# Re-ordering four places of a one-core attention and mixture-of-experts kernel: gate loads, GpSimd's weight subtraction, a low half, warming

## The edit

ScalarE issues the loads of the second and third part of the output gate behind the first tile's exponentials, no longer ahead of them, and the SP queue no longer waits for the rows of `mrow` ahead of the second tile's loads. GpSimd's subtraction of a weight piece is done in two halves, with the masks of the next tile and a wait for VectorE's decay of the state (`decayed`) in between. In the first group, the low half of `g` for slot 2 is made ahead of that slot's other VectorE work, and the first expert's chunks come one slot later. Four warming products stand behind the gate products, two fewer ahead of the first rows (16 for 18). VectorE splits two raw weight pieces of the second expert and GpSimd four (three and three before); GpSimd issues 7 gathers of rows ahead of its pieces, and not 8.

```diff
-RAW_DVE = 3
+RAW_DVE = 2
-WARM_RANKS, WARM_ROWS, WARM_FIRST = 8, 18, 3
+WARM_LOGITS, WARM_RANKS, WARM_ROWS, WARM_FIRST = 4, 8, 16, 3
# SP queue
-            sp.wait_ge(mrow_in, 32)
             load_tile(1)
# GpSimd
-            def split_piece(hi, lo, src):
+            def split_piece(hi, lo, src, half):
...
+                w = lo.shape[-1] // 2
+                cols = slice(half * w, (half + 1) * w)
+                pool.wait_ge(piece_hi, n_split + 1)
+                ins = pool.tensor_tensor(lo[:, cols], src[:, cols], hi[:, cols].bitcast(F32), ALU.subtract)
+                if half == 1:
+                    ins.then_inc(piece_lo, 1)
...
             for t in range(1, TILES):
                 pool.wait_ge(xtile_done, t)
-                mish_split(t - 1)
+                mish_split(t - 1, 0)
                 if t < TILES - 1:
                     mask_exps(t + 1)
-                    if (t + 1) % CHUNKS != CHUNKS - 1:
-                        weigh_k(t + 1)
-            mish_split(TILES - 1)
+                if t % CHUNKS != CHUNKS - 1:
+                    pool.wait_ge(decayed, updates(t))
+                mish_split(t - 1, 1)
+                if t < TILES - 1 and (t + 1) % CHUNKS != CHUNKS - 1:
+                    weigh_k(t + 1)
+            mish_split(TILES - 1, 0)
+            mish_split(TILES - 1, 1)
...
-            for b in range(8):
+            for b in range(7):
                 load_rows(b)
# ScalarE
-            act.wait_ge(mrow_in, 32)
-            for c in range(1, 3):
-                load_ogate(c)
...
             exps_of(0)
+            act.wait_ge(mrow_in, 32)
+            for c in range(1, 3):
+                load_ogate(c)
             open_gate(0)
# VectorE, slot of the middle layer (ScalarE's and VectorE's chunks of the first expert: first_hi, first_lo
# of chunk m - 2 from slot 2 on, before: of chunk m - 1 from slot 1 on)
+                def part_lo():
+                    dve.wait_ge(hi_done, s - 1)
+                    if not (first and m < 4):
+                        dve.wait_ge(y_made, s - 3)
+                    dve.tensor_tensor(g_lo[b][:], g_buf[b][:], g_hi[b][:].bitcast(F32), ALU.subtract).then_inc(lo_done, 1)
+
+                if first and m == 2:
+                    part_lo()
...
-                if not (first and m < 2):
-                    dve.wait_ge(hi_done, s - 1)
...
+                if not (first and m < 3):
+                    part_lo()
# TensorE, behind the last gate products
                 last_logits(i)
+            keep_warm(EY_PS, WARM_LOGITS)
```

More of the change, by code:

```diff
@@ L487, in _, with mish_split @@
             n_split = 0
-            def split_piece(hi, lo, src):
+            def split_piece(hi, lo, src, half):
                 nonlocal n_split
[L492 to L498, removed]
+                w = lo.shape[-1] // 2
[4 more added lines that the diff above has]
+                    ins.then_inc(piece_lo, 1)
+                    n_split += 1
+            def mish_split(n, half):
                 s = stage[n % 2]
                 if n < 2 * NKC:
-                    c, half = n // 2, n % 2
-                    at_ = c * FF + half * 1024
+                    at_ = n // 2 * FF + n % 2 * 1024
                     split_piece(wts[:, W_IN_HI + at_:W_IN_HI + at_ + 1024],
-                                wts[:, W_IN_LO + at_:W_IN_LO + at_ + 1024], s[:])
+                                wts[:, W_IN_LO + at_:W_IN_LO + at_ + 1024], s[:], half)
                 else:
@@ L507, in mish_split @@
                     a, b = c0 * DM, (c0 + cn) * DM
-                    split_piece(wts[:, W_OUT_HI + a:W_OUT_HI + b], wts[:, W_OUT_LO + a:W_OUT_LO + b], s[:, 0:b - a])
+                    split_piece(wts[:, W_OUT_HI + a:W_OUT_HI + b], wts[:, W_OUT_LO + a:W_OUT_LO + b], s[:, 0:b - a], half)
             def weigh_k(t):
@@ L577, in _ @@
                 split_raw(2, j)
-            for b in range(8, BLOCKS):
+            for b in range(7, BLOCKS):
                 load_rows(b)
@@ L715, in _ @@
                     turn_hi(TILES - 1)
-                    continue
-                if m == 1:
+                if m == 2:
                     act.wait_ge(xT_lo, 2 * TILES)
-                first_hi(m - 1)
-            first_hi(FCH - 1)
+                if m >= 2:
+                    first_hi(m - 2)
+            for m in range(FCH - 2, FCH):
+                first_hi(m)
             with act.Fori(1, GROUPS) as n:
@@ L927, in slot @@
                     dve.tensor_tensor(g_buf[b1][:], q_buf[b1][:], w_buf[b1][:], ALU.mult).then_inc(g_done, 1)
-                if not (first and m < 2):
-                    dve.wait_ge(hi_done, s - 1)
-                    if not (first and m < 4):
-                        dve.wait_ge(y_made, s - 3)
-                    dve.tensor_tensor(g_lo[b][:], g_buf[b][:], g_hi[b][:].bitcast(F32), ALU.subtract).then_inc(lo_done, 1)
+                if not (first and m < 3):
+                    part_lo()
             def keep_acc(n):
@@ L959, in _ @@
                     turn_lo(TILES - 1)
-                    continue
-                if m == 1:
+                if m == 2:
                     dve.wait_ge(piece_lo, MISH_PIECES)
-                first_lo(m - 1)
-            first_lo(FCH - 1)
+                if m >= 2:
+                    first_lo(m - 2)
+            for m in range(FCH - 2, FCH):
+                first_lo(m)
             with dve.Fori(1, GROUPS) as n:
```

## The program it belongs to

```python
for t in range(S):                       # gated attention, 2 x 8 heads, 768 steps, head size 40
    m_new = max(f[t] + m, i[t])
    C = exp(f[t] + m - m_new) * C + exp(i[t] - m_new) * outer(v[t], k[t])
    n = exp(f[t] + m - m_new) * n + exp(i[t] - m_new) * k[t]
    y[t] = sigmoid(o_gate[t]) * (C @ q[t]) / max(abs(n @ q[t]), 1)
x = y as 1536 x 320
h = x @ w_in                             # 320 x 2048
x2 = (h * tanh(softplus(h))) @ w_out     # 2048 x 320
logits = x2 @ w_gate; e = argmax(logits) # 8 experts, one per token
out = softmax(logits)[e] * sigmoid(x2 @ w_output_gate)[e] * (relu(x2 @ w1[e]) @ w2[e])
```

## Where the time went without the edit

| what | value |
|---|---|
| median of 3 runs | 472.88 us (470.97 to 527.63) |
| the profiled execution | 471.57 us, span 469.8 us |
| busy: PE, DVE, ACT, POOL | 448.3 (95%), 339.2 (72%), 233.2 (50%), 212.2 (45%) us |
| the chain that ended last, by engine | PE 87%, DVE 5%, issue 2%, ACT 1%, POOL 1% |
| 21 to 48 us (attention tiles), 27 us | PE busy 26.20, DVE 25.72, POOL 18.22, DMA share 0.69 |
| 95 to 130 us (first group), 35 us | PE busy 33.31, DVE 34.55 |
| 130 to 278 us (the other groups), 148 us | PE busy 147.34, DVE 106.22 |
| 278 to 297 us (sorting), 19 us | PE busy 16.11, DVE 12.25, mean granted clock 0.73 |
| granted clock by the microsecond | 1.00 at 282 to 283, 0.99 at 283 to 284, 0.50 from 284 to 294, 0.89 at 294 to 295, 1.00 after |

### Its profile

The page is one execution under the profiler, slowest core; times in us unless marked ns, Lnnn a source line. Parts: engine busy times, 40 slices in busy tenths (PEclk is TensorE's granted clock), DMA queues, the critical chain, the costliest instruction groups (busy, mean ns, idle before and its releaser), DMA issues.

```text
span 469.8 us, 9523 instructions
## 1 busy us (share of the span) xinstructions
PE 448.3 (95%) x2980; PEld 409.2 (87%) x2980; DVE 339.2 (72%) x726; ACT 233.2 (50%) x494; POOL 212.2 (45%) x222
## 2 busy tenths in 40 slices
PE   7999999889999999999999997899999999999993
PEld 3788798789999999999999983589989999999893
DVE  5699899799997677767775757876576665765662
ACT  1697777498886667666666647212332223400000
POOL 3477777321121112111111100897499985986101
PEclk9999999999999999999999995999999999999997
DMA  4966776311201000100010087444854346412000
GB/s 130 298 185 161 193 185 177 91 45 44 70 3 43 0 1 1 42 0 0 0 42 0 0 273 262 112 134 138 233 144 135 113 135 218 140 62 80 20 10 2
DMA packets 36211, 46.08 MB, mean 98 GB/s; under 512 B 15596, under 2 KB 29040, under 8 KB 36176
## 3 DMA queue, kind: packets, MB, share of 16 engines
q1 hardware_dynamic: 33396, 38.02, 27.6%
q0 software_dynamic: 1824, 5.09, 3.9%
q10 hardware_dynamic: 956, 2.51, 1.5%
HBM read 41.57 MB, written 5.08 MB: 99 GB/s over the span
## 4 chain that ended last, share of the span: by engine, by line
PE 87%; DVE 5%; issue 2%; ACT 1%; POOL 1%; ACTq 0%; DVEq 0%; POOLq 0%
PE ps L1305 19%; PE ps L1307 19%; PE ps L1306 18%; PE ps L1242 4%; PE ps L1174 4%; PE ps L1483 3%; PE ps L1209 2%; PE ps L1321 2%; PE ps L1319 2%; PE ps L1348 2%; PE ps L1221 2%; PE ps L1250 2%; PE ps L1457 2%; PE ps L1455 2%; PE ps L1232 1%
## 5 line engine op out<-in xcount | busy, mean ns | idle before, releaser
L550 POOL TENSOR_SCALAR u_buf<-u_buf 128x384 f32<-128x384 f32 x64 | 33.8, 528 | 149.7 <-ACT u_buf L675 149.7
L570 POOL TENSOR_TENSOR wts<-raw,wts 128x1024 fp32r<-128x1024 f32 (+2 forms) x39 | 84.4, 2207 | 7.6 <-ACT wts L751 7.6
L751 ACT ACTIVATE wts<-raw 128x1024 fp32r<-128x1024 f32 (+2 forms) x42 | 40.1, 982 | 82.1 <-DMA raw<-w 82.1
L915 DVE SCALAR_TENSOR_TENSOR n_buf<-u_buf 128x384 f32<-128x384 f32 x64 | 35.5, 555 | 37.6 <-POOL u_buf L550 37.6
L1305 PE MATMUL ps<-wts,g_hi 128*128 128x320 f32 x192 | 59.5, 310 | 2.3 <-DVE g_lo L932 2.3
L1307 PE MATMUL ps<-wts,g_lo 128*128 128x320 f32 x192 | 59.3, 309 | 0.0
L1306 PE MATMUL ps<-wts,g_hi 128*128 128x320 f32 x192 | 59.0, 307 | 0.0
L675 ACT ACTIVATE u_buf<-ps 128x384 f32<-128x384 f32 x64 | 31.3, 489 | 45.8 <-PE ps L1321 45.7
L1305 PE MATMUL ps<-wts,hT 128*128 x152 | 48.5, 319 | 0.0
L1307 PE MATMUL ps<-wts,hT 128*128 x152 | 47.0, 309 | 0.0
L1306 PE MATMUL ps<-wts,hT 128*128 x152 | 46.9, 309 | 0.0
(11 more groups left out here) (227 smaller groups left out, 1165.0 us busy)
## 6 DMA issues: line engine op xcount, KB each, us to landing
raw<-w SPq DMA_DIRECT2D x14, 512.0 KB, 5.3
raw<-w SPq DMA_DIRECT2D x14, 480.0 KB, 6.0
raw<-w SPq DMA_DIRECT2D x14, 256.0 KB, 6.7
stage<-w_out SPq DMA_DIRECT2D x5, 480.0 KB
raw<-w SPq DMA_DIRECT2D x7, 320.0 KB, 7.7
stage<-w_in SPq DMA_DIRECT2D x4, 512.0 KB
kT_sb<-kT SPq DMA_DIRECT2D x24, 80.0 KB
sig_o<-o_gate ACTq DMA_DIRECT2D x3, 640.0 KB, 5.0
```

Of the source, the lines that this page charges most:

```text
L550: pool.tensor_scalar(u_buf[b][:], u_buf[b][:], E20, 0.0, ALU.min, ALU.max).then_inc(c_done, 1)
L570: pool.tensor_tensor(lo, src, hi.bitcast(F32), ALU.subtract).then_inc(raw_lo, 1)
L751: act.activation(hi, src, ACT.Copy).then_inc(raw_hi, 1)
L915: dve.scalar_tensor_tensor(out=n_buf[b][:], in0=u_buf[b][:], scalar=2.0, in1=u_buf[b][:], op0=ALU.add, op1=ALU.mult).then_inc(n_done, 1)
```

## Expected

TensorE was taken to bound nearly everything, so gains come only where it visibly waits: 1.0, 1.0, 0.7 and 0.6 us, 3.3 us off about 472 us, giving 468.8 us, between 466.0 and 472.0.

## Measured

Run time went up by 9.7%.

The changed kernel takes 517.1 us (median of 4, 516.18 to 519.68), 1.097 times the kernel before (95% interval 1.089 to 1.105): some 45 us slower, where 3 us less were forecast. Some executions are slower without the change as well (of the kernel before two of the four beside these, 501.50 and 527.63 us, and none of the twenty beside experiments 1 to 4; one of ten, 518.65 us, with tile loads ahead of the piece), and the ratios leave those executions out.

What follows compares the result with a forecast made beforehand.

Steps and rivals of the forecast that it cites:

- the strongest one to a slower kernel: Attention: second half ends about 1.5 us later, SP queue sends next keys later, each tile waits 0.3 us or more; 475 us.
- Earlier start: Start: ScalarE's first exponentials no longer wait for mrow rows and load issues; 1.0 us of nearly 3 us counted.
- Attention: Attention tiles: halves give back 0.55 us per tile, but TensorE is packed; early-tile and sequence-end waits remain, 1.0 us.
- First group: First group: TensorE waits 1.69 us for the first low half; VectorE then paces the second, so 0.7 us.
- Sorting: Sorting: two fewer warming products ahead of the first rows save 0.4 us, a clock staying up some tenths more; 0.6 us.
- One raw piece less on VectorE: Moving one raw piece from VectorE: worth nothing, because the scales it waits for next arrive when the piece ends.

Runs made afterwards that it cites:

- experiments 1 to 4: Changed kernel with whole pieces, 469.98 us; kernel before with halves alone, 517.49; changed kernel with loads ahead of the piece, 470.73; changed kernel with warming products added, 474.23.

## Looking back

### Why the prediction was wrong

**The main cause.** Splitting GpSimd's weight subtraction in halves made the kernel slower: with the halves alone, put into the kernel before, it took 517.49 us, and with whole pieces put back into the changed kernel 469.98 us; the kernel before, beside both, took 470.15 to 472.65 us in twenty executions. The chain has three links, each seen and each cut by a run. The second half ends at 26.43 us, behind the next tile's masks, where the whole piece ended at 24.70 us. The piece's staging buffer is therefore free later, and the SP queue, which takes its instructions in order, sends the fourth tile's keys 1.73 us later; with those loads issued ahead of the piece the kernel took 470.73 us. TensorE waits 1.25 us for the keys, and in the microsecond from 33 us its granted clock falls from 1.00 to 0.50 (1.2 of 2.4 GHz) and stays there until 135 us; with warming products in the place of the wait, and the keys later still, it took 474.23 us.

**The size.** At half clock a tile takes 11.72 us where it took 6.27 us. From the fourth tile's scores to the middle layer that makes 44.5 us; the stretch that holds the wait makes 1.3 us.

**The step that failed.** The forecast did name this path as the strongest one to a slower kernel: the second half about 1.5 us later, the loads behind it in the SP queue, about 1 us of margin, so 0.3 us or more of waiting in a tile and 475 us in all. The path was right; the shift was 1.73 us, and of it the margin took 1.1 us (with the halves alone 1.0 of 2.70 us), as forecast. Two things failed. The small one is the length of the wait: the change's own earlier start, which the forecast counted as a gain, made TensorE ready 0.80 us earlier for keys that came later, and so it waited 1.25 us. The one that decides is its price. The wait was priced as a wait, and a fall of the clock behind it was put at nothing, without a reason; it cost 44.5 us. Rows of the kernel before showed that idle time can cost more than itself. Timeline and windows view of its sorting stage:

```profile
284.76 0.48 PE L1413 MATMUL ps<-mask_b,ones_b 128*128 128x8 bf16 x12 [1.82 <-DVE mask_b L1009]
...
283.00:284.00 1.00, 0.00 (x0) 0.00 (x0) 0.85 (x4) 0.14 (x1) 0.00 (x0) 0.99 1.04 418
```

TensorE was idle from 283 us, the clock was at 0.50 from 284 us, and it came back only at 294 us. Read on the attention, where TensorE's products were back to back and set the pace, that row says that a lost clock nearly doubles everything up to the next rise. It does not say that every wait loses it (two in the middle layer, of 1.06 and 1.69 us, did not), but the chance of 0.03 for a time more than 2% slower left that cost out.

**That the clock would not come back.** While it was low, TensorE was busy for 37.00 of the 37 us from 48 to 85 us, and the clock stayed at 0.50. The Trainium skill's page "TensorE: Matmul & The Clock Gate" (section "Part 1: The HAM clock gate (the "warmup" mystery)") says that the throttled clock is the default "and activity releases the throttle". The trace agrees where dense products ran: it rose near 135 us, behind eight 128x384 products of the middle layer from 132.02 us on, and with a burst of 18 warming products from 57.97 us on it rose between 61 and 62 us, which brought the kernel to 489.77 us. It does not agree between 48 and 85 us, where the engine was busy all the time and the throttle stayed. The Trainium skill tells on the same page (section "HAM oscillation — how this bites in real kernels") of a kernel that loses the clock in waits for DMA of about 3 to 5 us; here the clock fell behind a wait for a DMA of 1.25 us.

**The gains that were forecast.** Earlier start, 1.0 us: the second tile's scores came 0.71 us earlier, so the direction was right and the size somewhat too large. Attention, 1.0 us: with the next tile's loads issued ahead of the piece the second slot of the middle layer came 1.90 us earlier, 1.25 us of it beyond the 0.65 us by which the second tile's scores were earlier in that run; the size was right there, but how much of it the halves gave and how much the earlier loads is not shown. With whole pieces it came 0.56 us earlier, which is no more than the earlier start. First group, 0.7 us: wrong. The first low half's 1.69 us wait went, 1.24 us of waiting came back at the second low half, and from the second slot of the middle layer to the last gate products the kernel took 191.82 us against 191.39 us. Sorting, 0.6 us: 0.98 us, from the last gate products to the first expert's, and 0.59 us with whole pieces back; the half clock there lasted some 3 us in the changed kernel, where it had lasted 10. One raw piece less on VectorE, nothing: from the first expert's products to the end 171.28 and 171.26 us. All of this together is worth about 1 us: with whole pieces back the kernel is at 0.9978 of the kernel before (0.9963 to 0.9994).

**What stays open.** What exactly makes a pause lose the clock is not settled. In the kernel before, a pause of 1.69 us at 96.4 us, between dense products of the middle layer, left it at 1.00; 1.25 us between the attention's products lost it, and all four executions of the changed kernel ran at a mean granted clock of 0.88 to 0.89. In the attention, too, length alone does not decide it: with the halves alone 0.98 us lost the clock, and with the wait for keys filled a wait of 0.94 us a few microseconds earlier did not. An added pause of 1.13 us, with the keys on time, took 518.08 us once and 471.05 us once, and beside it the kernel before took 472.35, 521.80 and 526.19 us; so that run can't tell whether the pause alone is enough.

### What to carry to other kernels

When TensorE's products are back to back, a wait that a re-ordering adds is not priced by its length alone: look for a stretch of half clock in the rows of the kernel before, and reckon what the stage would take at that clock until the next rise. Before work of a slow helper engine is moved back by a microsecond, follow what its end releases: here a buffer, through an in-order DMA queue, the loads of a later tile. Issue loads that the busiest engine needs ahead of those that wait for a buffer; where a wait cannot be removed, filling it can be far cheaper, 2.9 us here in place of 45 us.

### What the runs showed of the hardware that was not expected

The clock can stay at 0.50 for 100 us while the profile shows TensorE busy for 37.00 of 37 us. Sixteen more warming products in one place brought it back within about 4 us and saved 27 us of 517 us. A wait of 1.25 us between the attention's products was followed by half clock, and one of 0.98 us with the halves alone; waits of 0.64 and 0.94 us there, and of 1.06 and 1.69 us in the middle layer, were not.
